# Second scores of a two-mixture kernel: embeddings stationary, turned rows streaming

### Which function is being tuned?

```python
def _moe2_ref(x, expert_emb, tau, w1, w2):
    xn = x / (np.linalg.norm(x, axis=-1, keepdims=True) + 1e-06)
    en = expert_emb / (np.linalg.norm(expert_emb, axis=-1, keepdims=True) + 1e-06)
    logits = xn @ en.T / tau
    expert_idx = np.argmax(logits, axis=1)
    ...
        h = np.maximum(x[mask] @ w1[e], 0.0)
        out[mask] = gate_w[mask, None] * (h @ w2[e])

def reference(**kwargs):
    attn_out = _attn_ref(**attn_kwargs)
    ...
    x = _moe_ref(x=x, **moe_kwargs)
    return _moe2_ref(x=x, **moe2_kwargs)
```

### What does the change do?

The second scores are made the other way round: the embeddings are the stationary side, and the turned rows of two pairs of tiles stream in one product of 256 columns for each third. The 16 x 256 scores are copied to SBUF by ScalarE, turned back by two transposes on TensorE, and copied again. ScalarE squares two tiles of each group, VectorE the other two. In both mixtures the last gather, which nobody reads, is left out, and the store of the last block copies its indices before its rows are there and no longer waits for the stores before it. The helpers of the first scores lose parameters that they no longer need.

```diff
         logits = sb("logits", [P, T, 2 * E])
+        scores_t = sb("scores_t", [2 * E, 2, 2 * P])
...
+                def copy_store_idx(g, u):
+                    gp.tensor_copy(store_idx[:, u], store_rows[:, bass.ds(g * HALVES, HALVES)]).then_inc(idx_copied[m], 1)
+
+                def store_half(u, i):
+                    gp.indirect_dma_start(to, bass.IndirectOffsetOnAxis(store_idx[:, u, i:i + 1], 0),
+                                          y_slots[:, u, i, :], None, bounds_check=limit, oob_is_err=False).then_inc(stored[m], 16)
+
+                def store_block(g, u, copies=5):
+
+                    if isinstance(g, int):
                         pool.wait_ge(ids_ready[m], 2)
-                    if last:
-                        pool.wait_ge(stored[m], g * 32)
-                        pool.sem_inc(y_slots_free[m], 1)
-                        copy_idx()
-                        pool.wait_ge(idx_copied[m], g * 2 + 4)
-                        pool.sem_inc(pool_tick, 1)
-                        pool.wait_ge(half_ready[m], 1)
-                        store_half(0)
-                        pool.wait_ge(y_ready[m], g + 3)
-                        pool.sem_inc(pool_tick, 1)
-                        store_half(1)
-                        return
                     pool.wait_ge(y_ready[m], g + 3)
                     pool.sem_inc(pool_tick, 1)
-                    copy_idx()
-                    pool.wait_ge(idx_copied[m], g * 2 + 5)
+                    copy_store_idx(g, u)
+                    pool.wait_ge(idx_copied[m], g * 2 + copies)
                     pool.sem_inc(pool_tick, 1)
-                    if not first:
+                    if not isinstance(g, int):
                         pool.wait_ge(stored[m], g * 32)
                         pool.sem_inc(y_slots_free[m], 1)
                     for i in range(HALVES):
-                        store_half(i)
+                        store_half(u, i)
+
+                def store_last(g, u):
+
+                    copy_store_idx(g, u)
+                    pool.wait_ge(idx_copied[m], g * 2 + 3)
+                    pool.sem_inc(pool_tick, 1)
+                    pool.wait_ge(half_ready[m], 1)
+                    store_half(u, 0)
+                    pool.wait_ge(y_ready[m], g + 3)
+                    pool.sem_inc(pool_tick, 1)
+                    store_half(u, 1)
...
                 gather_before(0)
-                store_block(0, 0, first=True)
-                with pool.Fori(0, pool.snap(inner // 2)) as pair:
+                store_block(0, 0)
+                with pool.Fori(0, pool.snap(full // 2)) as pair:
                     for u in range(2):
                         g = 2 * pair + (1 + u)
                         gather_before(g)
                         store_block(g, (1 + u) % 2)
-                store_block(inner + 1, 1, last=True)
-                pool.wait_ge(stored[m], inner * 32 + 64)
+                gather_before(full)
+                store_block(full, 1)
+                store_block(full + 1, 0, copies=4)
+                store_last(full + 2, 1)
+                pool.wait_ge(stored[m], full * 32 + 96)
...
+            def group_scores(g):
+
+                pe.wait_ge(rows_t_ready[1], g + 1)
+                if g > 1:
+                    pe.wait_ge(scores_ready, g - 1)
+                to = banks[0:2 * E, 6 + g % 2, 0:2 * P].rearrange("e (i t) -> e i t", t=P)
+                for r in range(THIRDS):
+                    ins = mm(to, emb_t3[:, r, :], turned_rows(1, g)[:, r::THIRDS, :], start=r == 0, stop=r == THIRDS - 1)
+                ins.then_inc(logits_done[1], 1)
+
+            def turn_scores(g):
+                pe.wait_ge(scores_ready, g + 1)
+                if g > 1:
                     pe.wait_ge(logits_ready[1], g - 1)
                 for i in range(GROUP // 2):
-                    to = banks[:, logits_bank(m, g), i * 2 * width:(i + 1) * 2 * width]
-                    for r in range(THIRDS):
-                        ins = mm(to, turned_rows(m, g)[:, i * THIRDS + r, :], right[:, r, :], start=r == 0, stop=r == THIRDS - 1)
-                ins.then_inc(logits_done[m], 1)
+                    ins = nc.tensor.transpose(banks[:, g % 2, i * 2 * E:(i + 1) * 2 * E], scores_t[:, g % 2, i * P:(i + 1) * P],
+                                              ident[0:2 * E, 0:2 * E])
+                ins.then_inc(scores_turned, 1)
...
             keep_clock(26)
-            embeddings = (emb_t3, E)
             for g in range(NG):
                 turn_rows(1, g, g % 2, rows[:, g * GROUP:(g + 1) * GROUP])
                 if g > 0:
-                    group_logits(1, g - 1, *embeddings)
-            group_logits(1, NG - 1, *embeddings)
+                    group_scores(g - 1)
+                if g > 1:
+                    turn_scores(g - 2)
+            group_scores(NG - 1)
+            turn_scores(NG - 2)
+            turn_scores(NG - 1)
...
+            def take_scores(g):
+                act.wait_ge(logits_done[1], g + 1)
+                if g > 1:
+                    act.wait_ge(scores_turned, g - 1)
+                sc.copy(scores_t[:, g % 2, :], banks[0:2 * E, 6 + g % 2, 0:2 * P]).then_inc(scores_ready, 1)
+
+            def take_turned_scores(g):
+                act.wait_ge(scores_turned, g + 1)
+                sc.copy(logits[:, g * GROUP:(g + 1) * GROUP, 0:E],
+                        banks[:, g % 2, 0:GROUP * E].rearrange("p (i e) -> p i e", i=GROUP)).then_inc(logits_ready[1], 1)
...
-                for i in range(GROUP):
+                for i in range(GROUP // 2):
                     at = g * GROUP + i
                     ins = sc.activation(square[:, i], rows[:, at, :], ACT.Square, accum_out=sumsq[:, at:at + 1])
                 ins.then_inc(norms_ready, 1)
 
             for g in range(NG):
+                take_turned(1, g, g % 2)
+                if g > 0:
+                    take_scores(g - 1)
                 if g > 1:
-                    take_logits(1, g - 2, E)
-                take_turned(1, g, g % 2)
+                    take_turned_scores(g - 2)
                 squares(g)
-            take_logits(1, NG - 2, E)
-            take_logits(1, NG - 1, E)
+            take_scores(NG - 1)
+            take_turned_scores(NG - 2)
+            take_turned_scores(NG - 1)
+            act.wait_ge(dve_norms, NG)
...
                 v.tensor_tensor(rows[:, g * GROUP:(g + 1) * GROUP, :], first, second, ALU.add).then_inc(rows_ready[1], 1)
+                dve.wait_ge(rows_ready[1], g + 1)
+                if g > 0:
+                    dve.wait_ge(dve_norms, g)
+                half = slice(g * GROUP + GROUP // 2, (g + 1) * GROUP)
+                step(v.tensor_tensor(square[:, GROUP // 2:], rows[:, half, :], rows[:, half, :], ALU.mult))
+                v.tensor_reduce(sumsq[:, half], square[:, GROUP // 2:], AX.X, ALU.add).then_inc(dve_norms, 1)
```

More of the change, by code:

```diff
@@ L154, in attention_moe_moe @@
         blocks_in_all = [sb(f"blocks_in_all{m}", [P, 1], I32) for m in range(2)]
-        inner_blocks = [sb(f"inner_blocks{m}", [P, 1], I32) for m in range(2)]
+        full_blocks = [sb(f"full_blocks{m}", [P, 1], I32) for m in range(2)]
         expert_pairs = [sb(f"expert_pairs{m}", [P, E // 2], I32) for m in range(2)]
@@ L237, in attention_moe_moe @@
         norms_ready = sem("norms_ready")
+        dve_norms = sem("dve_norms")
+        scores_ready = sem("scores_ready")
+        scores_turned = sem("scores_turned")
         roots_ready = sem("roots_ready")
@@ L282, in turned_bank, with logits_bank @@
             return 6 if m == 0 and g == NG - 1 else 4 - 2 * u * m
[L284 to L288, removed]
+        def logits_bank(g):
+            return 5 if g == NG - 1 else 4
         def turned_rows(m, g):
@@ L491, in gather_before @@
                     gather_start()
[L493 to L500, removed]
-                        pool.wait_ge(ids_ready[m], 2)
-                    if last:
-                        pool.wait_ge(stored[m], g * 32)
-                        pool.sem_inc(y_slots_free[m], 1)
-                        copy_idx()
-                        pool.wait_ge(idx_copied[m], g * 2 + 4)
-                        pool.sem_inc(pool_tick, 1)
-                        pool.wait_ge(half_ready[m], 1)
-                        store_half(0)
-                        pool.wait_ge(y_ready[m], g + 3)
-                        pool.sem_inc(pool_tick, 1)
-                        store_half(1)
-                        return
+                def copy_store_idx(g, u):
[5 more added lines that the diff above has]
+                    if isinstance(g, int):
+                        pool.wait_ge(ids_ready[m], 2)
                     pool.wait_ge(y_ready[m], g + 3)
                     pool.sem_inc(pool_tick, 1)
-                    copy_idx()
-                    pool.wait_ge(idx_copied[m], g * 2 + 5)
+                    copy_store_idx(g, u)
+                    pool.wait_ge(idx_copied[m], g * 2 + copies)
                     pool.sem_inc(pool_tick, 1)
```

(57 more changed lines are left out.)

### What did one profiled run look like?

How to read it: one execution, slowest core, us unless ns; L and a number is a source line. 1 busy time by engine, 2 the same in 40 slices (tenths; PEclk the granted TensorE clock), 3 DMA queues, 4 the chain that set the end, 5 groups by cost and what they waited for, 6 DMA issues and landing times.

```text
span 1211.2 us, 28336 instructions
## 1 busy us (share of the span) xinstructions
PE 1109.2 (92%) x8013; PEld 1058.0 (87%) x8013; DVE 735.7 (61%) x1462; ACT 565.1 (47%) x1615; POOL 518.9 (43%) x726
## 2 busy tenths in 40 slices
PE   1889288999999999999999999979489999999997
PEld 0556176999999999999999999979479999999997
DVE  8999695556565655656556565431855665567663
ACT  2121285445454544545445454346544554456553
POOL 5888002444444444444444444400034444444444
PEclk9999689999999999999999999955589999999999
DMA  9444471313131131312213131189421313124511
GB/s 324 123 105 120 97 3 30 90 39 98 41 91 51 42 103 39 95 39 78 65 42 94 42 103 39 39 290 226 34 72 55 101 43 98 39 70 122 143 57 37
DMA packets 90935, 103.61 MB, mean 86 GB/s; under 512 B 31475, under 2 KB 76379, under 8 KB 90620
## 3 DMA queue, kind: packets, MB, share of 16 engines
q1 hardware_dynamic: 72828, 67.36, 24.0%
q0 software_dynamic: 18048, 35.52, 10.6%
HBM read 69.72 MB, written 34.69 MB: 86 GB/s over the span
## 4 chain that ended last, share of the span: by engine, by line
PE 82%; DVE 8%; POOL 3%; DMA 2%; issue 2%; ACT 2%; POOLq 0%; SPq 0%; DVEq 0%
PE banks L672 22%; PE banks L674 10%; PE banks L658 9%; PE banks L660 7%; PE banks L664 7%; PE banks L659 7%; PE banks L663 7%; PE banks L588 4%; PE banks L598 3%; DVE prods L940 2%; POOL prods L468 2%; PE banks L642 2%; PE banks L643 2%; PE banks L578 2%; PE banks L634 2%
## 5 line engine op out<-in xcount | busy, mean ns | idle before, releaser
L1114 DVE SCALAR_TENSOR_TENSOR h_lo<-banks,h_hi 128x256 fp32r<-128x256 f32 x736 | 312.3, 424 | 334.4 <-ACT h_hi L835 330.8
L835 ACT ACTIVATE h_hi<-banks 128x256 fp32r<-128x256 f32 x736 | 282.9, 384 | 419.0 <-PE banks L664 418.9
L672 PE MATMUL banks<-w_hl,h_hi 128*128 128x384 f32 x1472 | 465.8, 353 | 0.0
L674 PE MATMUL banks<-w_hl,h_lo 128*128 128x192 f32 x1472 | 367.5, 250 | 0.0
L674 PEld LDWEIGHTS banks<-w_hl,h_lo 128*128 128x128 f32 x1472 | 279.4, 190 | 0.0
L672 PEld LDWEIGHTS banks<-w_hl,h_hi 128*128 128x128 f32 x1472 | 276.6, 188 | 0.2
L480 POOL DMA_INDIRECT x_slots<-token_rows,gather_idx x192 | 190.4, 992 | 112.3 <-POOL gather_idx L473 81.9
L658 PE MATMUL banks<-x_hi_a,w_hi 128*128 (+1 forms) x736 | 226.4, 308 | 1.1 <-DVE x_hl_b L1074 0.8
L664 PE MATMUL banks<-x_hl_b,w_lo 128*128 (+1 forms) x736 | 207.2, 282 | 0.0
L659 PE MATMUL banks<-x_hi_a,w_lo 128*128 (+1 forms) x736 | 207.0, 281 | 0.0
L660 PE MATMUL banks<-x_lo_a,w_hi 128*128 (+1 forms) x736 | 206.6, 281 | 0.0
(11 more groups left out here) (165 smaller groups left out, 1362.4 us busy)
## 6 DMA issues: line engine op xcount, KB each, us to landing
raw<-in_moe_w SPq DMA_DIRECT2D x17, 768.0 KB
token_rows<-stage SPq DMA_DIRECT2D x28, 384.0 KB, 5.6
choices<-choice_rows SPq DMA_DIRECT2D x28, 384.0 KB, 5.0
raw<-in_moe_w SPq DMA_DIRECT2D x17, 512.0 KB
raw<-in_moe_w SPq DMA_DIRECT2D x34, 256.0 KB
x_halo<-in_x SPq DMA_DIRECT2D x2, 2688.0 KB, 15.4
token_rows<-rows SPq DMA_DIRECT2D x14, 384.0 KB, 13.2
x_slots<-token_rows,gather_idx POOLq DMA_INDIRECT x192
```

Of the source, the lines that this page charges most:

```text
L672: mm(y[:, i, 0:2 * D], h_hi[:, c % HBUFS, t], w2_hl[u][:, c, :, :], start=c == 0, stop=False)
L674: ins = mm(y[:, i, 0:D], h_lo[:, c % HBUFS, t], w2_hl[u][:, c, 0, :], start=False, stop=c == FC - 1)
L835: sc.activation(h_hi[:, c % HBUFS, :], banks[:, c % HBANKS, 0:BLOCK], ACT.Relu).then_inc(h_hi_ready[m], 1)
L1114: v.scalar_tensor_tensor(h_lo[:, c % HBUFS, :], banks[:, c % HBANKS, 0:BLOCK], 0.0, h_hi[:, c % HBUFS, :].bitcast(F32), ALU.max, ALU.subtr ...
```

### How long did it take before?

| what | value |
|---|---|
| time, median of 3 runs | 1212.66 us (1211.81 to 1212.79) |
| profiled execution: its own time, its span | 1213.03 us, 1211.2 us |
| mean granted clock of TensorE | 0.946 |
| busy share of the span: TensorE, VectorE, ScalarE, GpSimd | 92%, 61%, 47%, 43% |
| share of the chain that ended last: TensorE, VectorE | 82%, 8% |
| DMA, bytes moved | 103.61 MB |

### What happened to the run time?

The kernel now needs 1.3% less time.

| | kernel before | changed kernel |
|---|---|---|
| median time, us | 1212.24 (4 runs, 1210.63 to 1212.79) | 1197.09 (4 runs, 1196.03 to 1197.75) |
| ratio | 1 | 0.9874, 95% interval 0.986 to 0.9889 |
| profiled execution: time, span, us | 1213.03, 1211.2 | 1196.03, 1194.2 |
| mean granted clock | 0.946 | 0.967 |
| from the first load of choices to the first pick of routing 1, us | 789.98 to 849.83: 59.85 | 788.36 to 833.21: 44.85 |

The change is 15.15 us faster by the medians. The stage between the mixtures alone is 59.85 - 44.85 = 15.0 us shorter in the two traces. (Their spans differ by 17.0 us. Of that, 1.6 us lies ahead of the stage; 2.1 us stood already ahead of mixture 0, whose first gather index was copied at 190.66 us before and at 188.55 us after, behind work that is the same in both. Runs of the kernel before differ by that much among themselves.)

A forecast was written before the change was run, and what follows sets the result against it. The prediction took TensorE at half clock between the mixtures, 3.73 us a group, as the bound. 16 us from that stage and 1 us from the mixtures' ends gave 1212.7 - 16 - 1 = 1195.7 us; predicted 1196 us, range 1191 to 1209 us.

The forecast's parts named there:

- The clock as the hinge: Stage between the mixtures: new TensorE group 4.4 us at half clock, 2.2 us at full; clock staying 0.50 gives 1220.7 us.
- turning back: Two small TensorE transposes of the scores in each group: at most 0.45 us, likely 0.3 us at half clock.
- Why it rises: TensorE between the mixtures would mostly stream instead of changing stationary sides, so its clock rises within a few us, chance 0.8.
- The size of a group: Between the mixtures at full clock: TensorE 2.2 us, ScalarE about 2.3 us with handovers; fourteen groups of 2.35 us.
- The score passes: Six TensorE passes of 256 columns in each group, about 0.23 us a pass at full clock and 0.46 at half.
- The length of the stage: Between the mixtures: fourteen groups from 797 us, slow start and tail end near 834 instead of 849.8 us, 16 us gained.
- The slow start: First groups between the mixtures, before the clock rises: 2 us added to the stage.
- The ends of the mixtures: Last store of each mixture no longer waits for the landing before it: about 0.5 us each, 1 us in all.
- The squares: In each group between the mixtures: two squares on ScalarE at 0.35 us, two VectorE half passes of about 0.55 us.

### Why was the prediction right, and where its sizes were off?

The kernel became 15.15 us faster (1212.24 to 1197.09 us, ratio 0.9874, 0.986 to 0.9889) because TensorE's granted clock in the stage between the mixtures went from 0.50 to 1.00 (1.2 to 2.4 GHz). TensorE sets the pace of that stage before and after, and its time for a group fell from 3.73 to 2.52 us. The forecast was 1196 us, by this mechanism.

- **The clock as the hinge.** The prediction said that the new products would be dearer at half clock (4.4 us a group) and that only a rise of the clock would pay for them. Both parts held. Six new score passes took 2.65 us at half clock, where twelve old ones took 2.37 us; with transposes of 1.36 us and at least 0.22 us for turning back, the new group is an estimated 4.2 us or more there against 3.73 us (no run held it there for a whole group). At full clock the new group is dearer too: 2.52 us against 0.76 + 1.25 = 2.01 us for the old transposes and scores, read in a run that held the clock up by idle products. The saving in the stage is wholly the clock's.
- **That the clock is the cause was shown without the new products.** The old form with three idle products of 512 columns in each group ran at clock 1.00 and the kernel took 1198.24 us; with two, and the squares shared, 1196.12 us, the same as the change within the intervals. With one, the clock stayed at 0.50 and the kernel took 1217.23 us.
- **Why it rises.** The prediction said that an engine which mostly changes stationary sides is clocked down and one that mostly streams is clocked up. The runs agree in part. The old groups, in which TensorE was busy for all of 815 to 825 us, ran at 0.50. Entered at 1.00, both forms lost the clock behind a wait of 2.0 to 2.3 us for the second load; the new one had it back within 4 us (1197.39 us), the old one never (1211.28 us). The Trainium skill, TensorE: Matmul & The Clock Gate, section "What's actually happening", describes the slow clock as the default that is released by how busy the engine has been. The rise agrees with that, but here a TensorE without a pause for 50 us stayed at 0.50; what it did counted. It is wide streamed products that bring the clock, not the absence of weight loads: in the old form with two idle products a group, weight loads still filled 9.38 us of ten at 1.00. Which property of the wide products counts (columns or their time, bf16 or fp32) was not separated. The new form is no guarantee either: among twelve further narrow products in each group its clock swung between 0.50 and 1.00 in most groups (1244.88 us, one run).
- **The size of a group.** The prediction took 2.35 us, set by ScalarE (about 2.3 us with handovers), with TensorE at 2.2 us. It was 2.52 us, set by TensorE. The transposes were mis-sized: 2.2 us leaves them about 0.68 us, half of their 1.36 us, and the trace shows 0.90 us at full clock; turning back took 0.22 us instead of half of 0.3 us. The score passes were right (1.40 us for a forecast of 1.38 us). Over the twelve groups at full clock that is 2 us.
- **The length of the stage was right in part by luck.** From the start of these groups to the first pick of routing 1 the forecast adds up 14 x 2.35 + 2 + 2 = 36.9 us; the trace has 36.8 us (796.39 to 833.21 us). The 2 us that the twelve groups ran over were made up by about 1 us at the two ends of the chain (the transposes of the first group are done before it begins) and by a tail of 1 us instead of 2 us (832.22 to 833.21 us). The gain came out 1 us under the forecast 16 us because the forecast set the start at 797 us, where the chain of the old kernel has its first transposes at 798.29 us: from there the stage went from 51.5 to 36.8 us.
- **The slow start.** Forecast as 2 us; the first transposes in the chain took 1.55 us and the first scores 2.65 us instead of 0.90 and 1.40 us, 1.9 us more. Entered at full clock by 60 idle products ahead of it, the same part was 1.8 us shorter in the trace, and the median 1196.73 us, not to be told from the changed kernel's.
- **The ends of the mixtures.** The prediction counted 0.5 us each. Alone, that part gave nothing (1212.72 us, ratio 1.0005, 0.9996 to 1.0014). The step that failed was to take index copy and landing as standing in front of the store: the landing came while the last rows were being made, and from the start of those rows to the store it was 1.22 us with the copy made early and 1.44 us before.
- **The squares.** Shared alone they gave nothing (1211.95 us), and with all of them back on ScalarE the changed kernel took 1198.32 us with the same 2.52 us a group. So they carry at most about 1 us of the gain. With all squares on it ScalarE was busy without a pause, just at TensorE's pace.

The forecast was 16 us for the stage and 1 us for the ends; they measured 15.0 us and nothing beyond the noise.

### What carries over to other kernels?

Read the granted clock of a stage beside TensorE's busy share. A stage that is 100% busy at 0.50 may become faster by added streamed columns, even useless ones; it may also become slower, as with one idle product a group here (1217.23 us). Before rewriting products for the clock's sake, put two or three wide idle products into the loop: if the time falls, the clock was the bound, and one learns what it is worth; then compare both forms at the same clock. When converting durations between the two clocks, take them from rows at that clock: the six transposes here went from 1.36 us to 0.90 or 0.76 us and not to 0.68 us. And look at what ends last behind the stage: with the old products, two idle ones a group and the squares shared, the stage was 2.8 us shorter than in the changed kernel, and a wait for a store to `token_rows` took 1.2 us of that back.

### What did the runs show of the hardware?

- TensorE ran for 50 us without a pause at half clock, with transposes and products of 16 streamed columns. Added to each such group, one product of 512 bf16 columns left it at 0.50 (group 4.16 us) and two went with 1.00 (group 2.44 us).
- 26 idle products ahead of a wait of about 6 us had no measurable effect on the time (1196.92 us without them, 1197.09 us with them).
- Durations do not halve with the clock: twelve 16-column passes went from 2.37 to 1.25 us, six 256-column passes from 2.65 to 1.40 us, six transposes from 1.36 to 0.90 us or to 0.76 us. The transposes took 0.76 us at full clock behind narrow products, and did so too in the new form with added narrow products, where the wide ones followed them; behind the turning back they took 0.90 us. So it goes with what stands before them; why was not tried.
- The clock can fall and rise while TensorE works without a pause: in the run with the added narrow products, from the third such group on, the wide passes ran mostly at 0.50 and the narrow ones behind them at 1.00.
